# Delta-rule attention on one core: the state update of both batches in one product

**Profile.** How to read it: one execution, slowest core, us unless ns; L and a number is a source line. 1 busy time by engine, 2 the same in 40 slices (tenths; PEclk the granted TensorE clock), 3 DMA queues, 4 the chain that set the end, 5 groups by cost and what they waited for, 6 DMA issues and landing times. The chain is left out here.

```text
span 825.0 us, 26222 instructions
## 1 busy us (share of the span) xinstructions
PE 633.2 (77%) x11754; PEld 559.9 (68%) x11755; DVE 196.6 (24%) x403; ACT 187.1 (23%) x486; POOL 190.1 (23%) x493
## 2 busy tenths in 40 slices
PE   3458867677797866779105899999999999999864
PEld 2347756666686766653105899999999999995422
DVE  3224333343334232222403100110000110006103
ACT  5434333333333211123602001000000000004102
POOL 3364344543344521010470000000000000002730
PEclk9998677786756675579556999999999999999978
DMA  6787666557555353057246404224040330404986
GB/s 143 124 129 117 104 101 113 101 105 116 81 95 106 62 81 61 5 176 285 76 154 233 153 0 153 74 79 153 0 153 20 132 142 11 153 0 154 371 279 230
DMA packets 237184, 99.46 MB, mean 121 GB/s; under 512 B 206368, under 2 KB 229280, under 8 KB 237088
## 3 DMA queue, kind: packets, MB, share of 16 engines
q1 hardware_dynamic: 209824, 88.15, 40.5%
q10 hardware_dynamic: 24960, 4.72, 3.4%
q0 software_dynamic: 2304, 5.13, 1.7%
HBM read 77.65 MB, written 20.33 MB: 119 GB/s over the span
## 5 line engine op out<-in xcount | busy, mean ns | idle before, releaser
L830 PE MATMUL ebank<-xsT,wb 128*128 x768 | 144.9, 348 | 4.0 <-issue 3.9
L830 PEld LDWEIGHTS ebank<-xsT,wb 128*128 128x128 f32 x768 | 141.5, 191 | 5.4 <-issue 5.2
L838 PE MATMUL ebank<-hT,wb 128*128 128x216 f32 x768 | 142.8, 346 | 0.0
L838 PEld LDWEIGHTS ebank<-hT,wb 128*128 128x128 f32 x768 | 140.3, 190 | 0.0
L876 DVE TENSOR_SCALAR hT<-ebank 128x432 f32<-128x432 f32 x48 | 29.2, 607 | 249.1 <-PE ebank L830 249.1
L1183 POOL MEMSET own<- 128x8 f32 x1 | 0.1, 105 | 311.5 <-POOLq L753 311.5
L853 ACT COPY yT<-ebank 128x432 f32 x16 | 8.3, 520 | 233.6 <-PE ebank L838 233.6
L420 POOL TENSOR_TENSOR inv<-inv,tmp 128x15 f32<-128x15 f32 (+4 forms) x180 | 50.1, 278 | 14.1
L419 POOL TENSOR_TENSOR tmp<-blk,inv 128x15 f32<-128x15 f32 (+4 forms) x180 | 47.7, 265 | 13.3
L272 ACT ACTIVATE MB<-mask,bet 128x64 f32<-128x64 f32 x192 | 48.3, 336 | 0.0
L817 PE MATMUL ebank<-ident,x_rows 128*128 128x128 f32 x72 | 11.2, 331 | 45.2 <-DMA x_rows<-sorted_rows 45.2
(11 more groups left out here) (208 smaller groups left out, 795.7 us busy)
## 6 DMA issues: line engine op xcount, KB each, us to landing
wb<-in_moe_w SPq DMA_DIRECT2D x26, 1536.0 KB, 10.2
lt_rows<-LP SPq DMA_DIRECT2D x48, 128.0 KB, 4.0
TK<-inverse_rows SPq DMA_DIRECT2D x12, 512.0 KB, 4.3
x_rows<-in_moe_w SPq DMA_DIRECT2D x4, 1536.0 KB, 12.4
x_rows<-sorted_rows SPq DMA_DIRECT2D x4, 1155.0 KB, 10.3
k_sb<-in_k SPq DMA_DIRECT2D x48, 96.0 KB, 3.9
q_sb<-in_q SPq DMA_DIRECT2D x48, 96.0 KB, 3.4
v_sb<-in_v ACTq DMA_DIRECT2D x24, 192.0 KB, 4.3
```

The lines of the kernel that those rows point to most:

```text
L830: mm = pe.matmul(bank[b][:, at:at + WIN], wb1[:, half, i, f * P:(f + 1) * P], xsT[:, i, bass.ds(col, WIN)], start=(i == 0), stop=(i == KT ...
L838: mm = pe.matmul(bank[HB + d // PER][:, d % PER * WIN:(d % PER + 1) * WIN], wb2[:, half, f, d * P:(d + 1) * P], hT[:, f, :], start=(f == 0 ...
```

**Timings so far.**

| what | value |
|---|---|
| median of 3 runs | 828.13 us (827.51 to 828.62) |
| profiled execution, its own time | 826.68 us |
| span of that execution | 825.0 us |
| mean granted TensorE clock | 0.838 |
| TensorE busy, products / weight loads | 633.2 us (77%) / 559.9 us (68%) |
| VectorE busy | 196.6 us (24%) |
| first read of the state (line 166) to last addition to it (line 383) | 63.1 to 358.5 us |

**Reference program.**

```python
def _attn_ref(q, k, v, beta):          # 4 batches, 8 heads, 768 tokens, 48 wide
    k_n = k / (np.linalg.norm(k, axis=-1, keepdims=True) + 1e-06)
    state = np.zeros((B, H, D, D), dtype=np.float32)
    for t in range(S):
        kt, vt, bt = (k_n[:, :, t], v[:, :, t], beta[:, :, t, None])
        y[:, :, t] = np.einsum('bhd,bhde->bhe', q[:, :, t], state)
        v_old = np.einsum('bhde,bhd->bhe', state, kt)
        state = state + bt[:, :, :, None] * np.einsum('bhd,bhe->bhde', kt, vt - v_old)
    return y
```

**Patch.** The state update of a set was 16 products of 64 x 64 weights and 48 columns, one for each head of each batch. It becomes 8 products, one for each head: the weights are the keys of both batches (128 tokens by 64), and the moving operand is 96 wide, with one batch's values in the upper partitions of the first 48 columns, the other's in the lower partitions of the last 48, and zeros elsewhere. For this `UB` gets a second column block and is zeroed once at the start; VectorE fills its two diagonal blocks with two operations on 64 partitions in place of one on 128. The state's layout follows, and the products that read it or `UB` get other indices.

```diff
--- before.py
+++ after.py
@@ -86,8 +86,8 @@
         W = sb("W", [P, 2, H, C2])
         ZB = sb("ZB", [P, 2, H, D])
         U1 = sb("U1", [P, H, D])
-        UB = sb("UB", [P, H, D])
-        ST = sb("ST", [P, 2, 2, NPAIR, D])
+        UB = sb("UB", [P, H, 2, D])
+        ST = sb("ST", [P, 2, NPAIR, 2, D])
         bet_row = sb("bet_row", [16, CHUNKS, 2, C])
         bet = sb("bet", [P, CHUNKS, 2, 2, NPAIR])
         sq = sb("sq", [P, 2 * H, D])
@@ -148,7 +148,7 @@
             for m in range(CHUNKS):
                 mm = pe.transpose(UY[:, 0, 16 * m:16 * m + 16], bet_row[:, m].rearrange("p f t -> p (f t)"), ident[0:16, 0:16])
             mm.then_inc(s_bt, 1)
-            pe.wait_ge(zeroed, 4)
+            pe.wait_ge(zeroed, 5)
 
             def turn(s):
                 pe.wait_ge(kn_rdy, s // 2 + 1)
@@ -164,7 +164,7 @@
                     for g in range(2):
                         for f in range(2):
                             mm = pe.matmul(ZS[half(f), g, at + p * D:at + (p + 1) * D], KQ[half(g), c % RING, w, p, half(f ^ g)],
-                                           ST[half(g), c % 2, f, p], start=first or p == 0, stop=first, skip_group_check=True)
+                                           ST[half(g), c % 2, p, f ^ g], start=first or p == 0, stop=first, skip_group_check=True)
                 return mm
 
             turn(0)
@@ -241,13 +241,13 @@
                         for g in range(2):
                             for f in range(2):
                                 mm = pe.matmul(ZS[half(f), g, ZC + p * D:ZC + (p + 1) * D], LP[half(f ^ g), c % RING, 1, g * NPAIR + p],
-                                               UB[half(f ^ g), g * NPAIR + p], start=False, stop=True, skip_group_check=True)
+                                               UB[half(f ^ g), g * NPAIR + p, f ^ g], start=False, stop=True, skip_group_check=True)
                     mm.then_inc(pe_y, 1)
                     for p in range(NPAIR):
+                        at = ZC + p % 2 * 2 * D
                         for g in range(2):
-                            for f in range(2):
-                                mm = pe.matmul(UY[half(g), f, ZC + p * D:ZC + (p + 1) * D], k_sb[half(f ^ g), c // 2 % K_RING, c % 2, 2 * p + g],
-                                               UB[half(f ^ g), g * NPAIR + p], start=True, stop=True)
+                            mm = pe.matmul(UY[half(g), p // 2, at:at + 2 * D], k_sb[:, c // 2 % K_RING, c % 2, 2 * p + g],
+                                           UB[:, g * NPAIR + p].rearrange("p j d -> p (j d)"), start=True, stop=True)
                     mm.then_inc(pe_s, 1)
 
         @block.scalar
@@ -317,6 +317,7 @@
             dve.memset(k_sb[:, :, :, :, D:DP], 0.0).then_inc(zeroed, 1)
             dve.memset(q_sb[:, :, :, :, D:DP], 0.0).then_inc(zeroed, 1)
             dve.memset(ST[:], 0.0).then_inc(zeroed, 1)
+            dve.memset(UB[:], 0.0).then_inc(zeroed, 1)
             dve.memset(UY[:, 1, 0:ZC], 0.0).then_inc(zeroed, 1)
             links = 0
 
@@ -373,13 +374,15 @@
                     dve.tensor_tensor(heads(ZB[:, 1]), heads(ZB[:, 0]), pairs(UY[:, :, 0:ZC]), ALU.subtract).then_inc(ev_z2, 1)
                 if c is not None:
                     dve.wait_ge(pe_u2, c + 1)
-                    dve.tensor_tensor(heads(UB[:, :, :]), pairs(UY[:, :, 0:ZC]),
-                                      bc(bet[:, c // 2, :, c % 2].unsqueeze(3), [P, 2, NPAIR, D]), ALU.mult).then_inc(ev_ub, 1)
+                    for j in range(2):
+                        ins = dve.tensor_tensor(heads(UB[half(j), :, j]), pairs(UY[half(j), :, 0:ZC]),
+                                                bc(bet[half(j), c // 2, :, c % 2].unsqueeze(3), [C, 2, NPAIR, D]), ALU.mult)
+                    ins.then_inc(ev_ub, 1)
                 if n % 2 == 0 and n // 2 + 1 < CHUNKS:
                     norm(n // 2 + 1)
                 if c is not None:
                     dve.wait_ge(pe_s, c + 1)
-                    state = ST[:, c % 2].rearrange("p f q d -> p f (q d)")
+                    state = ST[:, c % 2].rearrange("p (b e) j d -> p b (e j d)", b=2)
                     dve.tensor_tensor(state, state, UY[:, :, ZC:2 * ZC], ALU.add).then_inc(ev_s, 1)
 
         @block.gpsimd
@@ -502,7 +505,7 @@
             queries_in(1)
             sp.wait_ge(zeroed, 3)
             flat = tinv_dram.rearrange("m p r k c -> (m p) (r k c)")
-            zero = ST[:, :, :, :, :].rearrange("p x f q d -> p (x f q d)")[:, 0:512]
+            zero = ST[:, :, :, :, :].rearrange("p x q j d -> p (x q j d)")[:, 0:512]
             for i in range(2):
                 for j in range(2):
                     sp.dma_start(flat[P * i:P * i + P, 512 * j:512 * j + 512], zero).then_inc(zero_out, 16)
```

**Outcome.** New time over old: 1.0049, so close to no change.

The changed kernel takes 832.91 us (median of 13 runs, 829.01 to 836.63) against 828.62 us before (13 runs, 825.0 to 831.69). The ratio is 1.0049 with a 95% interval of 1.0028 to 1.007: slower by 4.1 us, between 2.3 and 5.8. The profiled execution took 834.73 us, 1.8 us over its median, and the one of before 826.68 us, 1.9 us under its own; the two traces therefore differ by more than the kernels do, and sums over a whole trace are good to a few microseconds only.

The account below looks back on a forecast made before the run. TensorE, running its products in program order, was taken to set the attention's pace. State update +5 us, scaling +4 and fewer instructions -3 sum to +6 us; leaning a little toward the rival gave 832 us, range 819 to 843.

Parts of the forecast that it names:

- one term, the scaling: VectorE's scaling in the attention: each half operation takes 0.56 us, hidden behind transposes, exposed in seven slots, +4 us.
- third term: TensorE in the attention: 32 fewer of about 784 instructions a set, 4% of roughly 60 us of waits, -3 us.
- over 24 sets that is +5 us: State update on TensorE: a set's 16 records take about 1.3 us against 1.1, half the records, each twice as wide.
- The rival: Instruction supply paces the whole 295 us recurrence: 12 us fall away, first two terms hide, about 817 us; chance faster 0.30.

**Why the prediction was right.**

Measured were 832.9 us, forecast 832 us with a range of 819 to 843. The direction and the size hold, and the mechanism of one term, the scaling, is as it was put. That the sum came so close is partly luck: the price of the state product was put too low, a gain beside it was not foreseen, and a third term did not appear.

**The main cause: the scaling's second operation.** The prediction said that the beta scaling, cut into two operations of 64 partitions, takes twice as long, is hidden where transposes stand between it and the output product, and adds 7 x 0.56 us in the seven sets where TensorE already waits for it. So it was: an operation on half the partitions took 555 ns against 558 ns for the whole, and the wait before the output product rose from 4.7 to 8.5 us, in the last seven sets alone. With the scaling cut in two and nothing else changed, the kernel took 833.5 us against 831.2 us, +2.6 us by the ratio of the runs (0.7 to 4.6). With the new state product but the output product fed from one whole operation, the wait was back at 4.6 us and the time at +0.6 us (-1.2 to 2.4). The two parts add up to 3.2 us, which agrees with the 4.1 us (2.3 to 5.8) of the whole change. The scaling's loss is the one that stands clear of the noise; the intervals overlap and leave room for up to 2.4 us from the product.

**The step that failed: "over 24 sets that is +5 us" for the state product.** First, the price of the product itself was too low: the prediction put a set's 16 records at about 1.3 us against 1.1. At the low clock (granted 0.5) they took 1.55 us against 1.07, and from the start of the state product to the next read of the state it was 1.48 us against 0.91; added up over 23 sets, from the starts in the trace, 30.6 us against 21.9, +8.7 us.

Second, the prediction held everything else still. In the trace after, the read of the state took 37.6 us in place of 43.3 and the score products 20.7 in place of 25.7, 10.7 us less for the same instructions. For the read of the state the trace shows why, more of it ran at the high clock of 2.4 GHz: the whole read of a set ran at a granted clock of 1.0 in 8 of 24 sets against 3 before, with a mean of some 220 ns a record where it is 305 ns at 0.5. In the traces this goes with the new form and not with the cut scaling: the two lines together took 69.0, 65.2 and 63.0 us in the three kernels with the old product (before, scaling cut alone, product twice) and 58.3, 54.7 and 50.4 us in the three with the new one, one trace each. Why the high clock falls on these products is not settled: the mean granted clock from 63 to 300 us was 0.72 before and 0.75 after, but also 0.75 with the scaling cut alone, so it is the place of the high stretches and not their sum that goes with the form.

Loss and gain do not meet in the same sets. In the first 17, the product's steps grew by 5.1 us (16.3 to 21.4) while nearly all of the gain fell there, and the stretch took 222.6 us before and 223.4 after. In the last seven the read of the state gained 0.9 us only, and the product cost in full: these sets took 73.4 us before, 76.8 with the new product and the old wait, 77.9 with the scaling cut alone and 79.4 in the changed kernel. That the gain in the first 17 makes up for this, as the +0.6 us of the whole run would have it, is likely but not shown: these sets were no shorter than the 222.6 us of before in any trace with the new product. Issued twice, the new form added 12.7 us and the old one 15.0, no difference outside the uncertainty.

**The third term, -3 us for 4% fewer instructions, did not appear.** TensorE's idle time without a visible releaser was 62.1 us before and 62.1 us after; it moved, mostly to the second product of the triangular inverse (18.0 to 31.8 us there). In the four other kernels tried it was between 57 and 73 us. A saving of 3 us is too small to be seen in that spread, so it is not refuted, only not shown.

**The rival did not come about.** If the supply of instructions had paced the whole recurrence, 32 fewer instructions a set would have given 12 us. The first 17 sets, where the longer scaling is hidden, took 222.6 us before and 223.4 us after. That the supply has a price can still be seen from the other side: with the old product issued twice, 64 instructions more a set, the same 17 sets took 236.7 us and the idle time rose from 62 to 73 us, while with the new product twice, which has the instruction count of the kernel before, they took 225.3 us although the product's own steps had more than doubled, from 16.3 to 36.2 us.

**What to carry to other kernels.**

Fewer products are no gain when each is as much wider and takes twice the array: compare columns times the parts held, not counts. By that measure the two forms here are equal, and the wider one still took 1.55 us against 1.07. Look at what the new layout asks of the engine that fills it: an operation on half the partitions cost as much as one on all (555 against 558 ns), and here that second operation, in seven places without cover, was the loss that stood clear of the noise. If a padded operand is wanted, let the consumer that comes first read a plain copy and build the padded one behind it; that brought the kernel back level within the uncertainty (+0.6 us, -1.2 to 2.4), though not below. And read a stage by its parts: the same longer scaling was hidden in the first 17 sets and cost its full 0.57 us a set in the last seven.

**What the runs showed that was not expected.**

**The idle time without a releaser falls on a grid of 256 instructions.** Counted in the kernel before are the recorded instructions of TensorE (products and weight loads) between the end of one stall of over 1 us put down to "issue" and the end of the next, divided by 256 (the first from a stall that ends at 80.4 us):

```
stall ends at us   93.1  96.7 105.3 110.4 122.6 130.8 135.7 144.6
distance / 256     2.98  0.99  1.98  1.00  2.98  1.98  1.00  1.98
```

The rest of the recurrence goes on like this, in the kernel after too; the small shortfall fits the waits, which are not in the count. The instruction queue of the page moves blocks of the same kind; it is shown for the kernel before, the kernel after, and the old product twice:

```profile
q8 instruction: 82, 1.34, 0.7%
```

```profile
q8 instruction: 79, 1.29, 0.6%
```

```profile
q8 instruction: 88, 1.44, 0.7%
```

1.34 MB in 82 packets are 16.3 KB each, and the counts move as the program does: 3 packets fewer for 768 instructions fewer, 6 more for 1536 more. The stalls sit mainly in the 32 x 32 products of lines 205 to 232, where a stall lasts 1 to 3 us.

The packets of this queue tie the two together. During the recurrence they start 3.3 to 6.7 us apart in the six traces, yet each of the 183 stalls of over 1 us ends 1.2 to 1.8 us after a packet has landed. The waits for another engine, taken the same way, end anywhere from 0.1 to 4.7 us after one. So these stalls end, as far as traces can tell, because the next block of instructions has come; whether earlier blocks would make the kernel quicker was not tried.

The Trainium skill's page "Runtime: NRT & Kernel Launch", section "Instruction fetch mechanics", says that instructions are refilled in 16 KiB blocks of 256; the trace agrees in both numbers. The page calls the cost of crossing a block mostly hidden; here it is not: the 30 stalls of over 1 us hold 57.6 us of some 296 in the kernel before.

**A change of the array's division shows as a gap, one way.** After the state product's records of 128 x 64, the first weight load of the read of the state (line 166, quarters of 64 x 64) came with 0.22 us of idle time in the sets looked at in the trace; in all, line 166's weight loads stood idle for 3.9 us behind "issue", 17 times, against 0.7 us and 2 times before, when the state product (line 249) and line 166 both worked in quarters and their records overlapped. The other way, from the quarters of line 243 into the 128 x 64 records of line 249, only one such wait of 0.2 us is listed. The Trainium skill's page "TensorEngine Tiling (Array Packing)", section "Key Properties", says that changing the tiling mode drains TensorE; the 0.22 us in this direction are in line with that.
